# Attention, routed experts and a rational layer on one core: the most chosen expert first, with two reserved tiles made ready during attention

**Profile.** How to read it: one execution, slowest core, us unless ns; L and a number is a source line. 1 busy time by engine, 2 the same in 40 slices (tenths; PEclk the granted TensorE clock), 3 DMA queues, 4 the chain that set the end, 5 groups by cost and what they waited for, 6 DMA issues and landing times.

```text
span 1073.3 us, 18859 instructions
## 1 busy us (share of the span) xinstructions
PE 1022.4 (95%) x5780; PEld 854.7 (80%) x5782; DVE 735.3 (69%) x1144; ACT 590.7 (55%) x1114; POOL 175.3 (16%) x201
## 2 busy tenths in 40 slices
PE   8999953699999999999889999999999999999998
PEld 6999942588888888888678888888888888888886
DVE  5888876845332222222299998889988988888886
ACT  5888852243432222222186676667666666766764
POOL 3222216422131211211324400000000000000000
PEclk9999975899999999999999999999999999999999
DMA  7878753161511111111510011002001001000101
GB/s 238 274 246 256 227 172 104 62 231 40 194 49 39 41 46 39 46 42 37 208 44 21 1 49 29 0 0 78 0 0 64 14 0 49 10 0 0 40 1 39
DMA packets 35753, 81.30 MB, mean 76 GB/s; under 512 B 5406, under 2 KB 6142, under 8 KB 35712
## 3 DMA queue, kind: packets, MB, share of 16 engines
q1 hardware_dynamic: 30448, 64.52, 18.1%
q0 software_dynamic: 5264, 16.26, 4.5%
HBM read 62.67 MB, written 19.40 MB: 76 GB/s over the span
## 4 chain that ended last, share of the span: by engine, by line
PE 90%; DVE 6%; DMA 1%; issue 1%; ACT 1%; SPq 0%; DVEq 0%; POOL 0%; POOLq 0%; ACTq 0%
PE ps L1453 8%; PE ps L1455 8%; PE ps L1454 8%; PE ps L1441 8%; PE ps L1439 8%; PE ps L1440 8%; PE ps L1366 4%; PE ps L1368 4%; PE ps L1367 4%; PE ps L1345 4%; PE ps L1347 4%; PE ps L1346 4%; PE ps L1254 4%; PE ps L1233 3%; PE ps L1243 2%; PE ps L1355 2%
## 5 line engine op out<-in xcount | busy, mean ns | idle before, releaser
L1453 PE MATMUL ps<-wout_hi,gT_hi 128*128 128x512 f32 x384 | 151.5, 395 | 2.1 <-DVE gT_lo L1157 2.1
L1455 PE MATMUL ps<-wout_hi,gT_lo 128*128 128x512 f32 x384 | 149.7, 390 | 0.0
L1454 PE MATMUL ps<-wout_lo,gT_hi 128*128 128x512 f32 x384 | 149.5, 389 | 0.0
L807 ACT ACTIVATE den<-ps 128x512 f32<-128x512 f32 x96 | 57.5, 599 | 158.8 <-PE ps L1441 158.8
L1439 PE MATMUL ps<-x2T_hi,win_hi 128*128 (+1 forms) x336 | 130.9, 390 | 0.9 <-DVE num L1136 0.9
L1441 PE MATMUL ps<-x2T_hi,win_lo 128*128 (+1 forms) x336 | 130.8, 389 | 0.0
L1440 PE MATMUL ps<-x2T_lo,win_hi 128*128 (+1 forms) x336 | 130.7, 389 | 0.0
L1030 DVE TENSOR_TENSOR xT_lo<-ps,xT_hi 128x512 fp32r<-128x512 f32 x27 | 18.6, 691 | 117.4 <-ACT xT_hi L745 117.4
L1130 DVE TENSOR_TENSOR num<-num,ps 128x512 f32<-128x512 f32 x96 | 65.8, 685 | 44.3 <-ACT num L808 44.0
L752 ACT ACTIVATE hT_hi<-ps 128x512 fp32r<-128x512 f32 x52 | 30.9, 597 | 116.3 <-PE ps L1355 66.1
L758 ACT ACTIVATE h_sb<-ps 128x512 f32<-128x512 f32 x52 | 31.1, 597 | 104.3 <-PE ps L1347 104.3
(11 more groups left out here) (187 smaller groups left out, 2225.6 us busy)
## 6 DMA issues: line engine op xcount, KB each, us to landing
w_raw<-moe_w SPq DMA_DIRECT2D x32, 512.0 KB, 6.0
qk_in<-qk SPq DMA_DIRECT2D x32, 448.0 KB, 5.1
v_in<-v SPq DMA_DIRECT2D x32, 260.0 KB, 3.9
x_rows<-x_sb SPq DMA_DIRECT2D x32, 192.0 KB, 2.6
out<-out_sb SPq DMA_DIRECT2D x24, 256.0 KB, 2.1
x_raw<-y_rows SPq DMA_DIRECT2D x22, 256.0 KB, 2.7
wout_raw<-moe_w_out SPq DMA_DIRECT2D x4, 1024.0 KB, 7.6
win_raw<-moe_w_in POOLq DMA_DIRECT2D x16, 224.0 KB, 5.1
```

The lines of the kernel that those rows point to most:

```text
L1453: mm(bank, gT_hi[:, gs, tok], wout_hi[:, f, :], start=f == 0, stop=False, skip_group_check=True)
L1454: mm(bank, gT_hi[:, gs, tok], wout_lo[:, f, :], start=False, stop=False, skip_group_check=True)
L1455: last = mm(bank, gT_lo[:, gs, tok], wout_hi[:, f, :], start=False, stop=f == FD - 1, skip_group_check=True)
```

**Starting point.**

| what | value |
|---|---|
| time, median of 3 | 1077.17 us |
| profiled execution, its own time | 1075.15 us |
| its span | 1073.3 us |
| TensorE matmul busy | 1022.4 us (95% of the span) |
| VectorE busy | 735.3 us (69%) |
| 0 to 50 us: PE, DVE, ACT, POOL busy; moved | 46.95, 34.61, 35.02, 15.29 us; 250 GB/s |
| 50 to 100 us | 50.00, 43.40, 42.42, 13.73 us; 253 GB/s |
| 100 to 150 us | 47.66, 40.47, 38.78, 8.49 us; 185 GB/s |
| 150 to 200 us | 17.60, 39.89, 13.46, 29.06 us; 131 GB/s |
| 200 to 250 us | 47.31, 30.30, 22.20, 12.52 us; 152 GB/s |
| 250 to 300 us | 50.00, 20.59, 19.18, 13.58 us; 129 GB/s |
| 300 to 350 us | 50.00, 11.74, 11.64, 10.96 us; 43 GB/s |

**Computes.**

```python
# attention: for each chunk of 32 queries, 8 memory keys and up to 56 others
scores = scale * np.matmul(q_c, k_full.transpose(0, 1, 3, 2))
scores = scores - np.max(scores, axis=-1, keepdims=True)
a = np.exp(scores)
a = a / (np.sum(a, axis=-1, keepdims=True) + 1e-09)
out[:, :, c_start:c_end] = np.matmul(a, v_full)
...
# experts
logits = x @ w_gate + modality_bias[modality_id]
e_idx = np.argmax(logits, axis=1)
logits_s = logits - logits.max(-1, keepdims=True)
probs = np.exp(logits_s)
probs /= probs.sum(-1, keepdims=True) + 1e-09
gate_w = probs[np.arange(N), e_idx]
for e in range(E):
    mask = e_idx == e
    h = np.maximum(x[mask] @ w1[e], 0.0)
    out[mask] = gate_w[mask, None] * (h @ w2[e])
...
# rational layer
h = x @ w_in
P = a[0] + a[1] * h + a[2] * h2 + a[3] * h3
Q = 1.0 + np.abs(b[0]) * np.abs(h) + np.abs(b[1]) * h2
return (P / (Q + 1e-06)) @ w_out
```

**Patch.** The logits are worked on in five groups of blocks (`GROUPS`); the first four are ranked during attention. After block 15 the expert most chosen so far is picked; its weights are loaded during blocks 20 to 28 and split by GpSimd in steps 23 to 30. The first two tiles are filled from the tokens of the first 15 blocks that chose it (its count is raised to 256 where it has fewer), and tile 0 is gathered and transposed inside attention. Behind it the experts come by falling count (`key`, `earlier`). The gates are no longer sorted by matrix products into a table: they are stored to HBM as a column and fetched for each tile by an indirect DMA of one number per row, ahead of the scaling of its result. The TensorE fillers `products_of_slots` are gone. After attention TensorE runs `first_up`, with the ranks of the last five blocks in its middle. VectorE's small table steps are mostly kept, in another order, and some are added for ordering the experts.

```diff
 QK_SLOTS, V_SLOTS, X_SLOTS = 4, 4, 4
 KINDS = 3
 WARM_ROWS = (28, 7)
-WARM_AGAIN = (11, 4)
+GROUPS = ((0, 8), (8, 15), (15, 21), (21, 27), (27, NB))
+IN_A = len(GROUPS) - 1
+CHOICE = 1
+SURE = GROUPS[CHOICE][1]
+SOON = 2
+RESERVED = SOON * P
+ROUNDER = 12582912.0
+FAVOUR = 1048576.0
+PREPARE, W1_LOADS, W2_LOADS = 5, (20, 21, 22, 23), (25, 26, 27, 28)
+SPLIT_STEPS = ((23, 25), (28, 30))
+SORT_STEP = 25
+WIN_STEPS = tuple(1 + k * 3 // 2 for k in range(14))
+SOON_AT = NB * E + 10 * E
+RANK_AT = NB * E
 
...
         load_v(2)
+        def w1_piece(j, expert, half):
+            cs = slice(j * DC // PIECES, (j + 1) * DC // PIECES)
+            sp.dma_start(raw_of[W1_LO][:, half, cs.start * F:cs.stop * F].rearrange("p (c f) -> p c f", f=F),
+                         w1[expert, :, :].rearrange("(c p) f -> p c f", p=P)[:, cs, :]).then_inc(w1_in[j], 16)
+
+        def w2_piece(j, expert, half):
+            fs = slice(j * FC // PIECES, (j + 1) * FC // PIECES)
+            sp.dma_start(raw_of[W2_LO][:, half, fs.start * D:fs.stop * D].rearrange("p (f d) -> p f d", d=D),
+                         w2[expert, :, :].rearrange("(c p) f -> p c f", p=P)[:, fs, :]).then_inc(w2_in[j], 16)
+
         for n in range(NB):
             if n + QK_SLOTS < NB:
                 load_qk(n + QK_SLOTS)
             store_x(n)
+            for j in range(PIECES):
+                if n == W1_LOADS[j]:
+                    if j == 0:
+                        sp.wait_ge(estar_done, 1)
+                        first_expert = sp.value_load(estar_tab[0:1, 0:1], min_val=0, max_val=E - 1)
+                    w1_piece(j, first_expert, 0)
+                if n == W2_LOADS[j]:
+                    if j == 0:
+                        sp.wait_ge(win_split, 2 * DC * (WA // WPIECE))
...
+        def split_ahead(which, c):
+            arrived, hi_kind, lo_kind = ((w1_in, W1_HI, W1_LO), (w2_in, W2_HI, W2_LO))[which]
+            for j in range(c * PIECES // 2, (c + 1) * PIECES // 2):
+                pool.wait_ge(arrived[j], 32)
+            cut = (c * WSPLIT, (c + 1) * WSPLIT)
+            G_.tensor_scalar(ring(ring_of, 0, hi_kind, *cut), ring(raw_of, 0, lo_kind, *cut), 1.0, 0.0, ALU.mult, ALU.add).then_inc(w_rounded[which], 1)
             pool.wait_ge(w_rounded[which], c + 1)
...
+            for k in range(8):
+                cut = (c * WSPLIT + k * WSPLIT // 8, c * WSPLIT + (k + 1) * WSPLIT // 8)
+                last = G_.tensor_tensor(ring(ring_of, 0, lo_kind, *cut), ring(raw_of, 0, lo_kind, *cut),
+                                        ring(ring_of, 0, hi_kind, *cut).bitcast(F32), ALU.subtract)
+            last.then_inc(w_split[which], 1)
...
+        for n in range(NB):
+            if n in WIN_STEPS:
+                pool.wait_ge(pv_done, n)
+                win_piece(WIN_STEPS.index(n) + 2)
+            if n == PREPARE:
+                prepare()
+            for g in range(IN_A):
+                if n == GROUPS[g][1] + 5:
+                    place(g)
+                    if g == CHOICE:
+                        soon()
+            for which in range(2):
+                if n in SPLIT_STEPS[which]:
+                    split_ahead(which, SPLIT_STEPS[which].index(n))
+            if n == SORT_STEP + 2:
+                for s in range(X_SLOTS):
+                    pool.wait_ge(x_stored[s], 16 * ((SURE - 1 - s) // X_SLOTS + 1))
+                pool.wait_ge(xg_zero, 2)
+                pool.wait_ge(tables_done, 1)
+                gather(0)
...
+        def fetch_gates(u):
+            nc.gpsimd.tensor_copy(tidx[:, :], idx[:, bass.ds(u, 1)]).then_inc(tidx_done, 1)
+            pool.wait_ge(tidx_done, u + 1)
+            settle(pool)
+            pool.indirect_dma_start(gate_col[:, :], None, gate_rows, bass.IndirectOffsetOnAxis(tidx[:, 0:1], 0),
+                                    bounds_check=N - 1, oob_is_err=False).then_inc(gate_in, 16)
+
         def rows_step(u):
             pool.wait_ge(xT_done, u)
             settle(pool)
             gather(u)
             scatter(u - 3)
-
-        gather(0)
-
-        for v in range(3):
-            last = nc.gpsimd.tensor_tensor(tile_gate[:, :, v, :], tile_hot[:, :, :], in_tiles(gate_parts[:, v, :]), ALU.mult)
-        last.then_inc(gate_hot_done, 1)
+            pool.wait_ge(gate_in, 16 * (u - 2))
+            settle(pool)
+            fetch_gates(u - 2)
...
         pool.wait_ge(xT_done, 1)
         gather(1)
-        for c in range(DC * F // WSPLIT):
-            split_first(W2_HI, W2_LO, 1, c)
+        place(IN_A - 1)
+        for s in range(X_SLOTS):
+            pool.wait_ge(x_stored[s], 16 * NB // X_SLOTS)
+        pool.wait_ge(tables_done, 2)
         pool.wait_ge(xT_done, 2)
         gather(2)
+        pool.wait_ge(gates_stored, 16)
+        fetch_gates(0)
+        pool.wait_ge(load_tab_done, 1)
         tiles = filled_tiles(pool)
         run_tiles(pool, 3, 1, tiles, rows_step)
+        last_u = last_tile(pool)
         scatter(last_tile(pool, 1))
+        pool.wait_ge(gate_in, 16 * last_u)
+        settle(pool)
+        fetch_gates(last_u)
...
+        def first_expert():
+
+            so_far = rank[:, SURE + CHOICE, :]
+            dve.wait_ge(rank_out, CHOICE + 1)
+            link(V.tensor_reduce(most[:, :], so_far, AX.X, ALU.max))
+            link(V.tensor_scalar(estar_e[:, :], so_far, most[:, 0:1], None, ALU.is_equal))
+            link(V.tensor_tensor(estar_e[:, :], estar_e[:, :], const("e_minus8", QB), ALU.mult))
+            link(V.tensor_reduce(estar[:, :], estar_e[:, :], AX.X, ALU.min))
+            V.tensor_scalar(estar_tab[:, :], estar[0:1, :], float(E), None, ALU.add).then_inc(estar_done, 1)
...
+                                hT_hi[:, half * 4:half * 4 + 4, :].bitcast(F32), ALU.subtract).then_inc(hT_lo_out, 1)
+
+        def by_e(ap, e=E):
+            return ap.rearrange("p (o e) -> p o e", o=1).to_broadcast([ap.shape[0], e, E])
+
+        def by_o(ap, e=E):
+            return ap.rearrange("p (e o) -> p e o", o=1).to_broadcast([ap.shape[0], E, e])
+
+        xT_lo_evac(0)
+        logits(IN_A)
+        maximal(IN_A)
+        first_maximal(IN_A)
+        link(V.tensor_tensor(lexp[:, :, :], lg[:, :, :], over_e(lmax[:, :]), ALU.subtract))
+        dve.sem_inc(ldiff_done, 1)
+        ranks(IN_A)
+        dve.wait_ge(rank_out, IN_A + 1)
+        for s in range(X_SLOTS):
+            dve.wait_ge(x_stored[s], 16 * NB // X_SLOTS)
+        lo, hi = GROUPS[IN_A]
+        cnt = rank[:, NB + IN_A, :]
+        link(V.tensor_tensor(cmp24[:, :, :], by_o(cnt, N // P), const("tile_start", QB).rearrange("p (e t) -> p e t", e=E), ALU.is_gt))
+        V.scalar_tensor_tensor(key[:, :], cnt, float(E), favour[:, :], ALU.mult, ALU.add)
+        link(V.tensor_reduce(ntile[:, :], cmp24[:, :, :], AX.X, ALU.add))
+        link(V.tensor_tensor(earlier[:, :, :], by_e(key[:, :]), by_o(key[:, :]), ALU.is_gt))
+        link(V.tensor_tensor(tri[:, :, :], by_e(ntile[:, :]), earlier[:, :, :], ALU.mult))
+        link(V.tensor_reduce(toff[:, :], tri[:, :, :], AX.X, ALU.add))
+        positions(IN_A)
+        dve.wait_ge(pos_done, IN_A + 1)
+        link(V.tensor_scalar(full[:, lo:hi], pos[:, lo:hi], 1.0 / P, 1.0 / (4 * P) - 0.5, ALU.mult, ALU.add))
+        link(V.tensor_scalar(full[:, lo:hi], full[:, lo:hi], ROUNDER, None, ALU.add))
+        link(V.tensor_scalar(pos_f[:, 0, lo:hi], full[:, lo:hi], ROUNDER, None, ALU.subtract))
+        link(V.scalar_tensor_tensor(pos_f[:, 1, lo:hi], pos_f[:, 0, lo:hi], float(-P), pos[:, lo:hi], ALU.mult, ALU.add))
+        V.tensor_tensor(slot_hot[:, lo:hi, :], *slots_of(lo, hi), ALU.is_equal).then_inc(last_hot_done, 1)
...
+        def rank_products(g):
+
+            lo, hi = GROUPS[g]
+            m = hi - lo
+            pe.wait_ge(onehot_done, g + 1)
+            if g >= 1:
+                pe.wait_ge(carry_done, g)
+            if g == CHOICE + 1:
+                pe.wait_ge(bumped, 1)
+            hot = onehot[:, lo:hi, :].rearrange("p i e -> p (i e)")
+            out = ps[0:QB, PL, RANK_AT:RANK_AT + (m + 1) * E]
+            mm(out.rearrange("p (i e) -> p i e", e=E), onesb[:, :], over_i(carry[:, g, :], m + 1), start=True, stop=False, skip_group_check=True)
+            mm(out[:, 0:m * E], before_pb[:, :], hot, start=False, stop=False, skip_group_check=True)
+            for s in range(1, m + 1):
+                last = mm(out[:, s * E:(m + 1) * E], onesb[:, :], hot[:, 0:(m + 1 - s) * E], start=False, stop=s == m, skip_group_check=True)
+            last.then_inc(rank_done, 1)
 
...
-        mm(ps[0:QB, 1, 0:NB * E], before_pb[:, :], hot, start=False, stop=True, skip_group_check=True).then_inc(rank_done, 1)
-        pe.wait_ge(tile_tok_done, 2)
-        for i in range(NB):
-            if i % (NB // 4) == 0:
-                pe.wait_ge(hot_done, i // (NB // 4) + 1)
-            last = mm(ps[:, 2, 0:2 * TCOLS], slot_hot[:, i, :], tile_tok[:, i, :, :].rearrange("p v t -> p (v t)"),
-                      start=i == 0, stop=i == NB - 1)
-        last.then_inc(sorted_done, 1)
-
-
```

(178 more changed lines are left out.)

527 lines of the change are left out of this document (246 added, 281 removed).

**Forecast.** The prediction took a serial chain behind attention to bound the kernel where the change acts. 36 us gained, less 7 us for attention and 2 us for gate fetches, gives 27 us: 1050 us, range 1038 to 1064 us.

**Effect.** The kernel now needs 2.6% less time.

The changed kernel takes 1048.94 us (median, 1048.18 to 1050.67) against 1077.18 us of before timed with it. The ratio is 0.9742, 95% interval 0.9725 to 0.9758: 28 us faster.

What follows compares the result with a forecast made beforehand.

Steps and rivals of the forecast that it cites:

- the main cause: Behind attention: most of a 58 us serial wait for table, tile 0's gather and expert tables goes; 36 us gained.
- the stretch behind attention: From attention to the steady expert tiles: steady state reached about 22 us after attention instead of 58, by work done.
- 2 us of waiting for ranks: Behind attention: about 2 us open until VectorE has the last ranks and tile 1's remainder.
- 9 us of waiting for tile 2: After the second up pass: sort and small VectorE steps for expert order and load tables, estimated at 9 us.
- attention's growth: In attention: VectorE's ranking, GpSimd's splits and 4 MB more loads lengthen it; 7 us taken off.
- splits hold VectorE: In attention: GpSimd's 4 splits of 2048 columns, 4.5 us each before, can hold VectorE; inside the 7 us.
- The rival that the gain comes from those cuts: GpSimd's splits cut in eight bring the gain; the kernel before with that cut falls below 1062 us; no chance given.
- the two held steps of 4.37 and 9.22 us: VectorE steps that ran as long as GpSimd's weight splits beside them; they shorten, counted within the 36 us.
- Falling order: Expert tiles by falling count: costs nothing, as loads of the third and fourth expert fit in a larger one's tiles.
- gate fetches: Behind each scatter: they fit in a 12 us tile, but may cost 2 us at the last tile.
- The strongest way to the other side: GpSimd's splits and ranking hold VectorE from block 15; 16 blocks grow 2.5 us each: 1081 us; slower by over 0.2%: 0.04.

**Why the prediction was right.**

The time was forecast as 1050 us, between 1038 and 1064 us, and 1048.9 us was measured. The direction and the main cause were right. That the sum was right to 1 us is luck: two of its terms were off by about 4 us each and made up for each other.

- **The main cause.** The forecast was that a serial preparation behind attention (table, rows of tile 0, weights, tables of experts) goes, and that TensorE passes from attention straight into expert products. That is what happened. From the end of attention to the steady tiles TensorE needs 29 us, with two up passes and a down pass done, where it needed 57 us with one up pass done. That is 28 us less, with one more tile of 12.25 us done: 40.3 us gained, 36 were forecast. With the first expert's weights alone loaded and split behind attention again the kernel takes 1074.0 us, 25 us more; GpSimd does both halves of the split there, which ScalarE and VectorE shared before, so this is the price of that form. With tile 0's rows alone found and fetched behind attention it takes 1057.6 us, 8.6 us more. So neither may be left out. What the early ranking is worth alone was not tried.
- **A sum that does not add up: the stretch behind attention.** The steady state was put at 22 us behind attention, counted by work done. The forecast's own parts give less: a tile of 12.25 us and a further up pass of 5.6, 2 us of waiting for ranks and 9 us of waiting for tile 2, less the tile done ahead, are 16.6 us; it names no other part. Measured were 16.8, but again with sizes that made up for each other. TensorE waited 4.6 us for tile 2, as it had the down pass of tile 0 beside VectorE's small steps (177.49 to 187.36 us), and 0.9 us elsewhere in this stretch. Against that, its first up pass began at the lower clock and took 8.0 instead of 5.6 us, and the sort and the transposes add to it.
- **The step that was mis-sized: attention's growth.** It was put at 7 us, for VectorE that is busy 40 to 43 us of 50 and now ranks, for GpSimd's splits of the first weights, and for 4 MB of loads, without a share for each. It was 11.1 us. With the weights' loads and splits taken out of attention, 7.1 of the 8.9 us by which the blocks grew were still there, so those splits and loads are 1.9 us. Some 3 us are TensorE's own rank products, sort and transposes of tile 0. The rest comes by way of VectorE. It is free for 0.44 us in a block of 4.20 us, and most bundles of ranking steps take 0.7 to 1.1 us, so the block behind such a bundle is longer. With the 27 blocks ranked in two groups instead of four the growth to the 25th block was half (2.9 instead of 5.8 us); the kernel as a whole was no faster (1050.5 us), as a later ranking step fell beside GpSimd's rounding of weights and took 1.90 us instead of 0.25. The forecast had VectorE's busy share and the ranking, but no free time per block to set against a bundle.
- **What GpSimd does to VectorE.** That splits hold VectorE was right, and it stayed small for the first weights only because they were cut in eight. With each split as one instruction the kernel took 1064.7 us, 16 us more, and a VectorE step of 0.2 us took up to 4.35 us. The forecast did not count the splits of the rational layer's weights, which run beside the ranking too: a ranking step of 0.20 us took 0.50 us where it ended with such a split of 1.13 us. Such splits make part of a bundle's length. How VectorE's share of the growth divides between the bundles' own length and these holds stays open, since two groups instead of four reduce both. The Trainium skill, page "SBUF — State Buffer", section "Who interferes with whom", says that a VectorE instruction with two SBUF inputs contends with a GpSimd instruction that reads SBUF. The trace agrees: the step that ended with the split reads two SBUF tiles, and the one ahead of it, with an input in PSUM, kept its 0.69 us.
- **The rival that the gain comes from those cuts.** The forecast counted the two held steps of 4.37 and 9.22 us inside its sum. In the kernel before, with the cuts alone, they took 0.47 and 0.24 us and the time fell by 4.9 us to 1072.6; the waits for the table and the rows stayed. So the cuts alone give at most 5 of the 28 us, but with preparation inside attention they are needed.
- **The clock was not in the forecast.** After the wait of 4.6 us TensorE ran at 1.2 GHz for about 6 us, and the up pass behind it took 8.3 instead of 5.6 us. So this wait cost its length and 2.8 us more. The wait of 1.62 us for the last scaling cost its length only: the granted clock behind it was 1.00.
- **Falling order and gate fetches.** The order was forecast to cost nothing and the fetches at the last tile at most 2 us. Both held: TensorE's wait for the last scaling is 1.6 us, 1.3 before, and the one for the rational layer's first rows 1.5 us, 0.7 before. Whether another order would cost something was not tried.
- **The strongest way to the other side,** attention longer by 2.5 us in each of 16 blocks, did not come: no block lasted more than 0.9 us over the 4.20 us. With the splits uncut four blocks lasted 7.8 to 8.7 us, so the mechanism is real and the cuts are what kept it away.

Left open: why the changed kernel's first gate products start 1.1 us later than before (23.64 instead of 22.53 us). No ranking lies ahead of them, and other kernels with the same code up to there start theirs 0.3 to 1.7 us later than before.

**What to carry to other kernels.**

In a pipelined stage whose bound engine seems to be one, look for the free time per period of the others (here 0.44 us of 4.20 on VectorE) and compare each piece of work that you slip in with that, not with the busy share. Preparation that ends up beside a busy stage is worth what stood in front of the next stage. Preparations that stand before the same product must all move: here the weights put back alone took 25 of the 28 us, the rows of one tile put back alone 8.6. Cut long GpSimd instructions that read SBUF wherever short VectorE steps lie beside them, and place short steps where none is under way.

**What the runs showed of the hardware.**

- Four GpSimd instructions of 4.5 us on 128x2048 floats in attention, in place of the same work in 32 pieces, cost 16 us of the kernel's time. Three of them held one VectorE step of 0.2 us each, for 3.37, 2.89 and 4.35 us; the other held none of the ranking steps. At the first, TensorE lost 2.6 us in waiting and then ran at half clock (16 products in 2.02 instead of 1.12 us).
- Rounding holds too: a VectorE step of 0.25 us beside GpSimd's rounding of 128x2048 floats took 1.90 us, as long as the rounding.
- The cutting has its price on GpSimd: eight instructions of 128x256 take 5.54 us, one of 128x2048 takes 4.52.
- TensorE's granted clock was 1.00 from 145 to 154 us, where it was busy with small products for 7.34 of 9 us and waited 0.31, 0.59 and 0.77 us for ScalarE. It was 0.50 (1.2 GHz) by 155 us, in attention's last block, and rose again at 165.06 us, within the first up products, which had begun at 160.68 us.
